# Attention and two MLPs on one core: GpSimd's long operations start right after the thresholds of their round

### What is the reference?

```python
# q, k, v: (4, 8, 576, 64), tau = 0.02
scores = scale * np.matmul(q, k.transpose(0, 1, 3, 2))
thresh = np.max(scores, axis=-1, keepdims=True) - tau
scores = np.where(scores >= thresh, scores, -1000000000.0)
scores = scores - np.max(scores, axis=-1, keepdims=True)
attn = np.exp(scores)
attn = attn / (np.sum(attn, axis=-1, keepdims=True) + 1e-09)
attn_out = np.matmul(attn, v)
x = attn_out.transpose(0, 2, 1, 3).reshape(2304, 512)
h = x @ moe_w_in                                   # 512 x 2048
x = (h * np.clip(h + 3.0, 0.0, 6.0) / 6.0) @ moe_w_out   # 2048 x 512
h = x @ moe2_w_in
out = (h - np.tanh(h)) @ moe2_w_out
```

### What does the change do?

One wait of GpSimd's program goes away. After the thresholds of a round, GpSimd waited until VectorE had masked the last unit of that round, and began the round's long operation then. It now begins once it has issued the thresholds, subject to the operation's own waits (on weights loaded, on ScalarE's rounded part, on the inverted sums). In round 4 of the last pair there are no units, and the wait was not made there. The order of GpSimd's instructions is as before.

```diff
                 for r in range(ROUNDS):
                     units = scored_in(r, last)
                     thresholds(i, par, units)
-                    if units:
-                        pool.wait_ge(masked, UNITS * i + units[-1] + 1)
                     if r == SUM_ROUND:
                         sum_pair(pool, i, raw, 2 * (i - par))
                     lo_rounds = LAST_LO_ROUNDS if last else LO_ROUNDS
```

### What did one profiled run look like?

How to read it: one execution, slowest core, us unless ns; L and a number is a source line. 1 busy time by engine, 2 the same in 40 slices (tenths; PEclk the granted TensorE clock), 3 DMA queues, 4 the chain that set the end, 5 groups by cost and what they waited for, 6 DMA issues and landing times.

```text
span 1070.2 us, 23725 instructions
## 1 busy us (share of the span) xinstructions
PE 1054.6 (99%) x8896; PEld 908.5 (85%) x8896; DVE 569.7 (53%) x1235; ACT 517.8 (48%) x961; POOL 380.7 (36%) x472
## 2 busy tenths in 40 slices
PE   7999999999999999999999999999999999999998
PEld 4777777777699888888888888888988898888887
DVE  6898888888724335335435455634533533533311
ACT  5788878878734334424333544522422423332322
POOL 1444444444532543533443544121212222222222
PEclk9999999999999999999999999999999999999999
DMA  6666675758586965866767787764565474564351
GB/s 168 204 201 202 194 228 184 211 181 240 207 292 250 342 244 214 311 241 247 295 226 262 274 319 261 288 227 157 201 225 205 142 282 150 194 219 185 109 206 60
DMA packets 82006, 236.72 MB, mean 221 GB/s; under 512 B 7424, under 2 KB 11520, under 8 KB 79872
## 3 DMA queue, kind: packets, MB, share of 16 engines
q1 hardware_dynamic: 81920, 235.56, 64.0%
HBM read 187.83 MB, written 47.71 MB: 220 GB/s over the span
## 4 chain that ended last, share of the span: by engine, by line
PE 95%; issue 1%; DVE 1%; ACT 0%; SPq 0%; DMA 0%; POOL 0%; DVEq 0%; POOLq 0%; ACTq 0%
PE h_ps L693 30%; PE y_ps L743 19%; PE y_ps L747 19%; PE turned L661 8%; PE scores L642 7%; PE turned L622 6%; PE h_ps L720 4%; DVE probs L1012 1%; PE scores L636 1%; PE turned L615 1%; PE turned L626 1%; SPq L371 0%; DMA consts<-tau_dram 0%; DVE probs L1021 0%; ACT probsT L860 0%
## 5 line engine op out<-in xcount | busy, mean ns | idle before, releaser
L591 POOL TENSOR_TENSOR g_lo<-g,g_hi 128x512 fp32r<-128x512 f32 (+1 forms) x160 | 185.9, 1183 | 511.0 <-ACT g_hi L941 511.0
L693 PEld LDWEIGHTS h_ps<-x_ops,slot 128*128 128x128 f32 x2688 | 339.0, 191 | 11.5
L693 PE MATMUL h_ps<-x_ops,slot 128*128 128x256 f32 x2688 | 342.0, 282 | 0.0
L843 ACT ACTIVATE expo<-probs,neg_max 128x576 f32<-128x576 f32 x144 | 109.3, 776 | 44.6 <-DVE probs L1012 43.3
L1012 DVE TENSOR_SCALAR_CACHE_REDUCE probs<-scores,consts 128x576 f32<-128x576 f32 x144 | 112.4, 814 | 14.2 <-PE scores L642 12.4
L743 PE MATMUL y_ps<-g_hi,wout_hi 128*128 128x512 f32 (+1 forms) x320 | 119.3, 373 | 0.0
L743 PE MATMUL y_ps<-g_hi,wout_lo 128*128 128x512 f32 (+1 forms) x320 | 119.2, 373 | 0.0
L743 PE MATMUL y_ps<-g_lo,wout_hi 128*128 128x512 f32 (+1 forms) x320 | 118.9, 372 | 0.0
L747 PE MATMUL y_ps<-wout_hi,g_hi 128*128 128x512 f32 x288 | 114.2, 397 | 0.0
L661 PEld LDWEIGHTS turned<-v_nat,probsT 128*64 128x64 f32 x2624 | 84.9, 137 | 34.3 <-issue 22.0
L1082 DVE TENSOR_TENSOR u<-h_ps,c 128x256 f32<-128x256 f32 x64 | 27.2, 424 | 162.7 <-PE h_ps L693 156.6
(11 more groups left out here) (89 smaller groups left out, 1388.0 us busy)
## 6 DMA issues: line engine op xcount, KB each, us to landing
slot<-ws SPq DMA_DIRECT2D x80, 1024.0 KB, 5.3
slot<-ws SPq DMA_DIRECT2D x64, 768.0 KB, 7.0
ws<-slot SPq DMA_DIRECT2D x16, 1024.0 KB, 5.2
ws<-prep SPq DMA_DIRECT2D x16, 1024.0 KB, 9.7
v_nat<-v_dram SPq DMA_DIRECT2D x16, 520.0 KB, 5.3
w_block<-w_in_dram SPq DMA_DIRECT2D x32, 256.0 KB, 5.4
wout_raw<-w_out_dram SPq DMA_DIRECT2D x32, 256.0 KB, 5.0
x_raw<-kT_dram SPq DMA_DIRECT2D x32, 144.0 KB, 4.4
```

The lines of the kernel that those rows point to most:

```text
L591: pool.tensor_tensor(g_lo[:, q % 2, fi, 0:width], g[:, fi, 0:width], g_hi[:, q % 2, fi, 0:width].bitcast(F32), ALU.subtract).then_inc(g_lo ...
L693: last = pe.matmul(h_ps[:, bank, 0:HALF_T], slot[:, q % 3, wp, a, kb * P:(kb + 1) * P], x_ops[:, b, xp, kb * HALF_T:(kb + 1) * HALF_T], st ...
L843: act.activation(expo[:, side], probs_at(w, 0, SEQ), ACT.Exp, bias=neg_max[:, side:side + 1], scale=-1.0).then_inc(exp_done, 1)
```

### What were the times without the change?

| what | us |
|---|---|
| median of 3 runs | 1071.04 (1070.9 to 1071.16) |
| the profiled execution, its own time | 1072.0 |
| its span | 1070.2 |
| PE busy in the span | 1054.6 (99%) |
| DVE busy | 569.7 (53%) |
| POOL busy | 380.7 (36%) |
| one pair of heads in the chain that ended last, from 171.38 to 188.98 | 17.6 |
| the last mask of attention (L1021) begins at | 289.09 |

### What happened to the run time?

The edit cost 1.5% of the run time.

The changed kernel takes 1087.66 us (median of 4 runs, 1087.56 to 1087.99) against 1070.97 us: 16.7 us slower, ratio 1.0153 with a 95% interval of 1.014 to 1.0165. In the traces, the last mask of attention begins at 305.70 us and not at 289.09, 16.6 us later. So all of the loss is made in attention. The profiled span of after is 1085.8 us, 15.6 us longer than before: the hand-over to the MLP gives 1.0 us back. (The profiled execution of before took 1072.0 us, 1.0 more than the median, so the two traces differ by 15.6 us where the medians differ by 16.7.)

What follows compares the result with a forecast made beforehand. Attention was taken as TensorE-bound, VectorE close behind and becoming the bound: 3.5 us a pair against 2.0 idle, some 26 us over 16 pairs, with up to 1.4 us gained at the end; 1096 us, 8 in 10 between 1078 and 1114.

Steps and rivals of the forecast that it cites:

- Slower, because masks are slowed by overlap: In attention, VectorE's masks would lengthen beside GpSimd's long operations, as subtractions did in the MLP; slower by over 0.2%: chance 0.85.
- The strongest way to the other side, masks that are not slowed: Masks in attention are not slowed beside GpSimd, only the 1.4 us gain at attention's end is left: 1069.6 us.
- Four overlaps of up to 1.0 us, 3.5 us a pair: Masks meet GpSimd's operations in rounds 0, 1, 3 and 4, each costing VectorE about 1.0 us; round 4 has one mask.
- VectorE becomes the bound, so a pair grows by what is over its idle time of 2.0 us: In attention, 3.5 us lost against 2.0 us idle: a pair grows by about 1.5 us, some 26 us over 16 pairs.
- The hand-over to the MLP, up to 1.4 us sooner: At attention's end the last normalization no longer waits 1.35 us for the last mask; first MLP products start up to 1.4 us sooner.

### Why was the prediction right in kind, and its size too high?

A pair of heads goes through five rounds, 0 to 4. In each, VectorE takes the scores of one or two units from PSUM and later masks them (one such operation is a mask), ScalarE makes the exponentials between the two, rounds a part of the weights and copies units for TensorE, and GpSimd has a long operation: a split (the low part of weights), two sums of weights or a normalization.

**Main cause of the measured 16.7 us.** GpSimd's long operations now run when VectorE begins its masks, and a mask, which reads two operands from SBUF, makes little headway until the GpSimd operation that it met is over: 1.75 us and not 0.81 under a split of 1.28 us. What reaches the end is mostly the loss of round 0. With the wait removed in that round alone the kernel took 1084.58 us against 1071.16, 13.4 us more; and with GpSimd's sums of that round cut to 8 of 256 columns, so that they started as early but were soon over, it took 1071.01 us. The loss of round 0 reaches TensorE by way of ScalarE, as told below.

**Slower, because masks are slowed by overlap: right.** The prediction took it from one place in the MLP, where VectorE's subtraction of two SBUF operands took longer beside GpSimd's splits. The masks lost 34.1 us in all (145.9 and not 111.8). The Trainium skill, page "SBUF — State Buffer", section "Who interferes with whom", states that a VectorE instruction with two SBUF inputs contends with a GpSimd instruction that reads SBUF, and section "SBUF: two separate sides" that whichever of these two starts first has the shared ports for its whole length while the other is fully blocked. The trace agrees with the order: masks that began under a GpSimd operation ended 0.61 to 0.62 us after it, and a split that began under a mask took 1.56 us and not 1.28 while the mask kept its 0.81. It does not show a full stop: a mask alone takes 0.81 us, so by estimate some 0.2 us of it (0.81 less 0.61) were done, or passed as start-up, while GpSimd still ran. No run varied the number of operands: that it matters rests on this statement of the Trainium skill, and on the taking of scores from PSUM, which no long GpSimd operation slowed (814 ns beside one, 813 alone).

**The strongest way to the other side, masks that are not slowed: did not come about.** That case stood at 1069.6 us. A kernel without slowed masks does land near it: with the wait removed only in the rounds in which GpSimd's operation is held up anyway until the masks are nearly over, masks took their usual 0.82 us and the kernel 1070.44 us.

**Four overlaps of up to 1.0 us, 3.5 us a pair: this step failed, too high.** The traces give 34.1 / 16 = 2.1 us a pair: in all some 14 us in round 0, 14 in round 3 and 6 in round 4. Round 1 has no such overlap: its split waits for ScalarE's rounding until the masks are nearly done, and then it is the split that is held (1.56 us). In round 4 the mask began 0.64 us after GpSimd did and lost only 0.44 us. With the wait removed in round 0 alone, then in round 3 alone, the masks lost 13.6 and 13.7 us over 15 pairs, 0.9 us a pair, near the assumed cost of one overlap.

**VectorE becomes the bound, so a pair grows by what is over its idle time of 2.0 us: this step failed too.** By it, the measured 2.1 us a pair would have cost next to nothing, but a pair in the middle of attention grew by 1.1 us (fourteen of them, from the start of the 10th mask to that of the 136th, took 260.8 us and not 245.5), and VectorE still stands idle for 3.06 of 40 us after the change. What counts is where in the pair the time is lost. VectorE has a pause of about 0.9 us at the start of round 0, where it waits for scores. Loss in round 3 alone is eaten by that pause (VectorE's waits for scores fell from 12.4 to 0.2 us in all) and costs 0.8 us of time, within the measurement's uncertainty; loss in round 4 alone costs 0.1 us. Loss in round 0 comes just behind the pause, and the pause stays: with the wait removed in round 0 alone VectorE was idle for 23.1 us of 200, nearly as before (24.6), and the kernel took 13.4 us more. The next scores are taken late, ScalarE's exponentials are late, and TensorE waits about 1.0 us a pair for the copy that ScalarE makes behind them (13.4 us in 15 waits, where before there were 0.9 us in 2). With ScalarE's rounding between the two cut from 0.61 to 0.20 us, that wait fell from 0.98 to 0.57 us, and the kernel took 1080.51 us and not 1084.58.

**The hand-over to the MLP, up to 1.4 us sooner: right, a little smaller.** TensorE's stand before the first product shrank from 1.5 to 0.5 us (and the span grew by 15.6 us where the last mask came 16.6 later). The operations of this end were slowed as well: under the earlier normalization the mask of the last unit took 1.18 us and not 0.81, and the two splits behind it took 3.03 us, where before they took 2.5. What that took from the gain was not measured.

The two failed steps erred in opposite ways. The overlaps were put 1.4 us a pair too high. The idle time that takes up the loss was put too high as well, at nearly all of 2.0 us a pair where some 1.0 took it up (2.1 lost, 1.1 of growth), which made the sum too low. So the forecast of 1096 us is nearer to the measured 1087.66 than its steps deserve, and that the time lies inside the stated range of 1078 to 1114 is in part luck.

Open: with the wait removed in round 0, 3 or 4 alone, the losses add up to 14.3 us, and the whole change cost 16.7. The traces show where the rest arises: the same fourteen pairs took 258.0 us with the wait removed in round 0 alone and 260.8 with all waits removed, and the last pair, which was left as it was in the runs of single rounds, took 0.6 us more than before. In the middle pairs the pause at round 0 is already used up before round 0's loss comes when all waits are gone; that this is the reason there was not tried.

### What carries over to other kernels?

A wait of GpSimd on VectorE may look idle in the profile and still be what keeps two operations apart; before removing it, look at what each side reads, and look in the trace for a place where two such operations already overlap. Then ask where in the cycle the lost time falls: here, behind a pause of the slowed engine it travelled on to the next engines in line, and in front of one it was free. Here one such wait of a cycle was worth 13.4 us and two others 0.8 and 0.1 us, for much the same lengthening of the masks (13.6, 13.7 and 11.0 us).

### What did the runs show of the hardware that was not expected?

- A mask that meets a GpSimd operation is not slowed by a share: whatever the operation's length, it ended 0.61 to 0.62 us after it (splits of 1.27 and 1.28 us, sums of 0.73 and 1.12 us; so did 60 of the 61 such masks of the changed kernel), and a second mask behind it ran in 0.81 us when GpSimd had nothing more. Under sums cut to 8 of 256 columns, which had at most 0.18 us left to run, masks kept their 0.81 us.
- It goes both ways: sums that began under a mask took 1.12 us and not 0.73, a split 1.56 and not 1.28.
- Taking scores from PSUM does not suffer beside a long GpSimd operation: 814 ns on average where they overlap and 813 where they do not, before the change.
